# Gate product in column tiles, an earlier first gather of ten row tiles, later logit groups, and attention's loads in parts

**Profiler page.** The page is one execution under the profiler, slowest core; times in us unless marked ns, Lnnn a source line. Parts: engine busy times, 40 slices in busy tenths (PEclk is TensorE's granted clock), DMA queues, the critical chain, the costliest instruction groups (busy, mean ns, idle before and its releaser), DMA issues.

```text
span 449.1 us, 7238 instructions
## 1 busy us (share of the span) xinstructions
PE 423.2 (94%) x2645; PEld 358.9 (80%) x2648; DVE 214.8 (48%) x286; ACT 195.1 (43%) x273; POOL 153.2 (34%) x127
## 2 busy tenths in 40 slices
PE   7798999999999999999499999999999999999993
PEld 4687899987889989778377888888888888888872
DVE  4487704869000687559271632224570272635440
ACT  2335525866112676192061732124782192735450
POOL 3413926000000000006664461122884255463761
PEclk9899968999999999999889999999999999999998
DMA  8999600000042003932648047111097416547100
GB/s 302 373 422 420 269 0 2 0 1 0 13 176 93 1 0 114 425 116 110 225 152 335 25 166 299 47 47 48 23 377 277 193 31 236 203 163 297 34 26 14
DMA packets 15002, 68.03 MB, mean 151 GB/s; under 512 B 2495, under 2 KB 3391, under 8 KB 10496
## 3 DMA queue, kind: packets, MB, share of 16 engines
q1 hardware_dynamic: 11776, 59.14, 33.2%
q0 software_dynamic: 2912, 8.13, 5.5%
q10 hardware_dynamic: 288, 0.41, 0.3%
HBM read 58.49 MB, written 10.49 MB: 154 GB/s over the span
## 4 chain that ended last, share of the span: by engine, by line
PE 80%; DMA 6%; DVE 5%; ACT 3%; issue 2%; POOL 1%; SPq 1%; POOLq 0%; DVEq 0%
PE ps L937 22%; PE ps L939 21%; PE ps L938 21%; DMA kv<-qkv 4%; PE ps L1189 3%; PE ps L1017 2%; PE ps L967 2%; PE ps L985 2%; PE ps L988 2%; DVE wx L863 2%; PE ps L1155 1%; PE ps L1030 1%; DMA xg<-x_early,gnow 1%; DVE cv L740 1%; DVE cv L732 1%
## 5 line engine op out<-in xcount | busy, mean ns | idle before, releaser
L416 POOL TENSOR_TENSOR wx<-raw_w,wx 128x1024 fp32r<-128x1024 f32 x21 | 53.6, 2568 | 14.7 <-ACT wx L560 14.6
L937 PE MATMUL ps<-wx,xT 128*128 128x512 f32 x136 | 54.6, 402 | 1.7 <-issue 1.7
L560 ACT CAST wx<-raw_w 128x1024 fp32r<-128x1024 f32 x56 | 54.8, 1058 | 1.8 <-issue 1.3
L937 PE MATMUL ps<-wx,hT 128*128 128x512 f32 x136 | 54.6, 401 | 0.7 <-POOL wx L416 0.7
L939 PE MATMUL ps<-wx,hT 128*128 128x512 f32 x136 | 53.1, 391 | 0.0
L939 PE MATMUL ps<-wx,xT 128*128 128x512 f32 x136 | 53.1, 391 | 0.0
L938 PE MATMUL ps<-wx,xT 128*128 128x512 f32 x136 | 53.0, 390 | 0.0
L938 PE MATMUL ps<-wx,hT 128*128 128x512 f32 x136 | 52.9, 389 | 0.0
L863 DVE TENSOR_TENSOR wx<-raw_w,wx 128x1024 fp32r<-128x1024 f32 x35 | 44.9, 1332 | 4.4 <-ACT wx L560 3.8
L460 POOL TENSOR_TENSOR bk<-ge 128x240 f32<-128x240 f32 x1 | 0.6, 588 | 129.7 <-DVE ge L825 129.7
L937 PE MATMUL ps<-x,win 128*128 128x384 f32 x128 | 44.3, 346 | 0.0
(11 more groups left out here) (158 smaller groups left out, 822.0 us busy)
## 6 DMA issues: line engine op xcount, KB each, us to landing
raw_w<-w_exp SPq DMA_DIRECT2D x28, 1024.0 KB, 7.2
qk<-qkv SPq DMA_DIRECT2D x7, 768.0 KB, 8.5
kv<-qkv SPq DMA_DIRECT2D x7, 768.0 KB, 10.1
raw_first<-w_exp SPq DMA_DIRECT2D x4, 1024.0 KB, 7.8
x_rows<-x2n SPq DMA_DIRECT2D x12, 256.0 KB, 2.4
x_early<-x2n SPq DMA_DIRECT2D x11, 256.0 KB, 2.1
win_raw<-w_in SPq DMA_DIRECT2D x1, 2048.0 KB, 11.4
woutT<-w_out_t SPq DMA_DIRECT2D x1, 2048.0 KB, 12.4
```

The costliest lines, as they stand in the source:

```text
L416: ins = nc.gpsimd.tensor_tensor(wx[:, slot, 1, c], raw, wx[:, slot, 0, c].bitcast(F32), ALU.subtract)
L560: nc.scalar.copy(wx[:, slot, 0, c], raw).then_inc(wx_hi[w], 1)
L937: mm(o, lh, rl, start=first, stop=False)
```

**Timings so far.**

- time, median of 3 runs: 451.21 us (450.98 to 451.5)
- time of the profiled execution: 451.01 us
- its span: 449.1 us
- TensorE busy: 423.2 us (94%)
- VectorE busy: 214.8 us (48%)
- ScalarE busy: 195.1 us (43%)
- GpSimd busy: 153.2 us (34%)
- mean granted TensorE clock: 0.973 of full speed
- data moved by DMA: 68.03 MB, mean 151 GB/s

**Task.**

```python
# attention: B, H, S, D = 2, 8, 768, 64
state = gamma * state + k[t] (outer) v[t]
y[t] = scale * q[t] @ state
# gated layer: d_model 512, d_ff 1024
h = relu(x @ w_in)
conv_out = sum over k of conv_w[k] * h shifted by k - 1
x2 = (h * sigmoid(conv_out)) @ w_out
# experts: E = 8, F = 1024
logits = x2 @ w_gate
local_gate = sigmoid(x2 @ w_local)
e[s] = argmax(logits[s]) if s == 0 or local_gate[s] < 0.5 else e[s - 1]
out[s] = softmax(logits[s])[e] * (relu(x2[s] @ w1[e]) @ w2[e])
```

**Modification.**

- Attention's loads: pair 1's keys and values come as two loads, its decay constants alone ahead of the values, the other pairs' constants after pair 2's queries and keys; `w_in` comes in four parts, one behind each of pairs 4 to 7. Scores of pair 1 are issued before its updates.
- The gate product is made in two stages: 8 matmuls with the gate weights stationary, four of them in four column groups of TensorE, 512 columns each; ScalarE copies the result to SBUF, and after the first column tile 8 matmuls with a selector matrix sum and turn it.
- The first logit group is issued half a column tile later (within f = 6), the second after the first row tile of k = 3.
- The first gather leaves out the last two row tiles and stands before GpSimd's weight parts of expert 0; one-hot products add both row tiles. All four W2 parts of expert 0 on GpSimd stand between the second and the third gather. The first block's `xT` is made in two halves, and VectorE's third W1 part of expert 1 follows `x_lo(1)` and `h_lo(0)`. Warm-up matmuls before W1: 2, not 6.

Declarations and some waits that only follow from this are left out of the diff.

```diff
@@ -111,7 +111,7 @@
     x2_rows = nc.dram_tensor("x2_rows", (T, DM), F32, kind="Internal").ap()
-    x2_early = nc.dram_tensor("x2_early", (T - P, DM), F32, kind="Internal").ap()
+    x2_early = nc.dram_tensor("x2_early", (T - 2 * P, DM), F32, kind="Internal").ap()
     KB = 1024
@@ -134,6 +134,7 @@
     woutT = at("woutT", [P, KD, FF], F32, 80)
+    wgp = at("wgp", [P, FF], F32, 112)
     hg = at("hg", [P, 2, KF, S], F32R, 112)
@@ -153,6 +154,7 @@
     slot_r = at("slot_r", [BE, S], F32R, 70)
+    oh0 = at("oh0", [P, 2, P], F32, 70)
     ge = at("ge", [P, TT, NG + 1], F32, 73)
...
@@ -292,7 +295,7 @@
         psX0 = ps[:, 4:8, 0:P]
-        psG = bank(7)
+        psW, psG = bank(2, 2), bank(7)
         psL, psLT = ps[:, 6:8, 0:HALF], bank(6)
@@ -321,16 +324,21 @@
             sp.dma_start(qk[0][:, :, HALF:S], qkv[0, :, 0:2, HALF:S]).then_inc(qk_in[0], 16)
-            for i in range(1, B * NP_):
+            sp.dma_start(qk[1][:], qkv[1, :, 0:2, :]).then_inc(qk_in[1], 16)
+            sp.dma_start(kv[1][:, 0, :], qkv[1, :, 2, :]).then_inc(k1_in, 16)
+            sp.dma_start(decay[:, 1], decay_c[:, 1]).then_inc(decay1_in, 16)
+            sp.dma_start(kv[1][:, 1, :], qkv[1, :, 3, :]).then_inc(kv_in[1], 16)
+            for i in range(2, B * NP_):
                 j = i % 4
...
                 sp.dma_start(qk[j][:], qkv[i, :, 0:2, :]).then_inc(qk_in[j], 16)
-                if i == 1:
-                    sp.dma_start(decay[:, 1:], decay_c[:, 1:]).then_inc(decay_in, 16)
+                if i == 2:
+                    sp.dma_start(decay[:, 2:], decay_c[:, 2:]).then_inc(decay_in, 16)
                 sp.dma_start(kv[j][:], qkv[i, :, 2:4, :]).then_inc(kv_in[j], 16)
-                if i == 4:
-                    sp.dma_start(win_raw[:], w_in).then_inc(win_in, 16)
+                if i >= 4:
+                    c = slice(1024 * (i - 4), 1024 * (i - 4) + 1024)
+                    sp.dma_start(win_raw[:, c], w_in[:, c]).then_inc(win_in[i - 4], 16)
                 if i == 5:
@@ -354,7 +362,7 @@
                 sp.wait_ge(x2_out, t + 1)
-                if t < TT - 1:
+                if t < TT - 2:
                     sp.dma_start(x2_early[t * P:(t + 1) * P, :], x2n[:, t % 3, :]).then_inc(x2_stored[t % 3], 16)
...
@@ -463,24 +473,22 @@
             nc.gpsimd.tensor_tensor(pay[:, :, 2, :], bk[:], wide(col[:, C_PT_LO, :]), ALU.mult).then_inc(r_pay, 1)
-            pool.wait_ge(r_rhot, TT // 3)
-            weights_lo(0, 0, 0, (0, 1))
             pool.wait_ge(g_table, 1)
             for j in range(3):
-                pool.wait_ge(x2_stored[j], 32 * ((TT - 2 - j) // 3 + 1))
+                pool.wait_ge(x2_stored[j], 32 * (TT // 3 - (j > 0)))
             nc.gpsimd.tensor_copy(gnow[:], gidx[:, 0:1]).then_inc(g_copied, 1)
...
                 xg[:], None, x2_early, bass.IndirectOffsetOnAxis(gnow[:, 0:1], 0),
-                bounds_check=T - P - 1, oob_is_err=False).then_inc(gathered, 16)
-            weights_lo(1, 0, 0, (0, 1))
+                bounds_check=T - 2 * P - 1, oob_is_err=False).then_inc(gathered, 16)
+            weights_lo(0, 0, 0, (0, 1))
             for j in range(3):
-                pool.wait_ge(x2_stored[j], 32 * (TT // 3) - 16 * (j == 2))
+                pool.wait_ge(x2_stored[j], 32 * (TT // 3) - 16 * (j > 0))
             pool.wait_ge(gathered, 16)
             gather(1)
-            weights_lo(1, 0, 0, (2, 3))
+            weights_lo(1, 0, 0, range(4))
             pool.wait_ge(tables, 1)
...
@@ -531,12 +539,12 @@
                     nc.scalar.copy(x1[:, 0, p, tb:tb + HALF], psY[n % 3]).then_inc(yhi_done, 1)
-                if i == 4:
-                    act.wait_ge(win_in, 16)
                 for n in {4: (0,), 5: (1, 2), 6: (3,)}.get(i, ()):
+                    act.wait_ge(win_in[n], 16)
                     c = slice(1024 * n, 1024 * n + 1024)
                     nc.scalar.copy(win[:, 0, c], win_raw[:, c]).then_inc(wb_hi, 1)
-            act.wait_ge(w2g_mm, 1)
+            act.wait_ge(wg_mm, 1)
+            nc.scalar.copy(wgp[:], psW).then_inc(wgp_done, 1)
             act.wait_ge(wout_in, 16)
@@ -630,8 +638,9 @@
 
-            act.wait_ge(x_first, 1)
-            nc.scalar.copy(xT[:, 0], psX0).then_inc(xT_hi, 1)
+            for n in range(2):
+                act.wait_ge(x_first, n + 1)
+                nc.scalar.copy(xT[:, 0, 2 * n:2 * n + 2], psX0[:, 2 * n:2 * n + 2]).then_inc(x0_hi if n == 0 else xT_hi, 1)
             act.wait_ge(tables, 1)
...
@@ -839,8 +850,9 @@
             dve.wait_ge(r_rhot, TT // 3)
-            v.tensor_scalar(oh0[:], rhot[:, TT - 1, :].bitcast(F32), bk[:, TT - 1, 0:1], None,
-                            ALU.mult).then_inc(oh_done, 1)
+            for n in range(2):
+                v.tensor_scalar(oh0[:, n, :], rhot[:, TT - 2 + n, :].bitcast(F32), bk[:, TT - 2 + n, 0:1], None,
+                                ALU.mult).then_inc(oh_done, 1)
             dve.wait_ge(r_tabs, 1)
...
@@ -897,11 +909,15 @@
             weights_lo(0, 0, 0, (2, 3))
-            dve.wait_ge(xT_hi, 1)
-            nc.vector.tensor_tensor(xT[:, 1], psX0, xT[:, 0].bitcast(F32), ALU.subtract).then_inc(xT_done, 1)
-            weights_lo(0, 1, 1, range(3))
+            for n in range(2):
+                dve.wait_ge(x0_hi if n == 0 else xT_hi, 1)
+                nc.vector.tensor_tensor(xT[:, 1, 2 * n:2 * n + 2], psX0[:, 2 * n:2 * n + 2],
+                                        xT[:, 0, 2 * n:2 * n + 2].bitcast(F32),
+                                        ALU.subtract).then_inc(x0_lo if n == 0 else xT_done, 1)
+            weights_lo(0, 1, 1, (0, 1), True)
             x_lo(1)
             h_lo(0)
+            weights_lo(0, 1, 1, (2,))
             with dve.Fori(0, E - 2, 2) as ee:
...
@@ -999,23 +1015,31 @@
                 values(i, 0)
+                if i + 1 < B * NP_:
+                    scores(i + 1, 0)
                 if i == 0:
                     updates(1)
-                if i + 1 < B * NP_:
-                    scores(i + 1, 0)
                 values(i, 1)
...
 
-            def gate_product():
-
-                pe.wait_ge(made, 2)
+            def gate_first():
+
                 pe.wait_ge(small_in, 32)
                 pe.wait_ge(wt_in, 16)
+                for a in range(2):
+                    for k in range(KD):
+                        last = mm(psW[WG * k:WG * k + WG, 512 * a:512 * a + 512], wgl[:, k, :],
+                                  woutT[:, k, 512 * a:512 * a + 512], start=True, stop=True)
+                last.then_inc(wg_mm, 1)
+
+            def gate_second():
+
+                pe.wait_ge(const_in, 16)
+                pe.wait_ge(wgp_done, 1)
                 for f in range(KF):
-                    for k in range(KD):
-                        last = mm(psG[:, (E + 1) * f:(E + 1) * f + E + 1], woutT[:, k, P * f:P * f + P],
-                                  wgl[:, k, 0:E + 1], start=(k == 0), stop=(k == KD - 1))
+                    last = mm(psG[:, (E + 1) * f:(E + 1) * f + E + 1], wgp[:, P * f:P * f + P],
+                              con[:, C_SEL:C_SEL + E + 1], start=True, stop=True)
                 last.then_inc(w2g_mm, 1)
@@ -1097,7 +1121,24 @@
 
-            gate_product()
+            def last_rows(t, first):
+
+                pe.wait_ge(x2_out, t + 1)
+                pe.wait_ge(oh_done, 2)
+                for k in range(KD):
+                    ins = mm(psX0[:, k, :], x2n[:, t % 3, P * k:P * k + P], oh0[:, t - TT + 2, :], start=first,
+                             stop=not first)
+                    if not first and k % 2 == 1:
+                        ins.then_inc(x_first, 1)
+
+            def first_rows():
+
+                pe.wait_ge(gathered, 16)
+                for k in range(KD):
+                    last = mm(psX0[:, k, :], xg[:, P * k:P * k + P], ident, start=False, stop=False)
+                last.then_inc(xg_free, 1)
+
+            gate_first()
             for b in range(B):
@@ -1114,9 +1155,11 @@
                                          x1[:, 0, k, tb], x1[:, 1, k, tb], k == 0, k == KD - 1)
+                        if f == 6 and a == 0:
+                            logits(b, 0)
                     last.then_inc(hp_done, 1)
-                    if f == 5:
-                        logits(b, 0)
+                    if u == 0:
+                        gate_second()
 
@@ -1127,8 +1170,8 @@
                         x2_part(b, j, k)
-                    if k == 2:
-                        logits(b, 1)
+                        if (k, j) == (3, 0):
+                            logits(b, 1)
                     if k == 4:
@@ -1149,6 +1192,10 @@
                                 inverse()
+                            if (j, k) == (5, 6):
+                                last_rows(TT - 2, True)
+                            if (j, k) == (5, 7):
+                                first_rows()
             def turn_x(g):
@@ -1156,11 +1203,15 @@
             def through_w1(g, slot, later):
-                pe.wait_ge(xT_done, g + 1)
```

(39 more changed lines are left out.)

**After the run.** New time over old: 0.9749, so faster.

The changed kernel took 440.98 us, median of 4 runs (438.3 to 442.01), against 451.36 us (450.98 to 453.25) for the kernel before. The ratio of the two is 0.9749, 95% interval 0.9708 to 0.9791, so about 11 us faster by the ratio (9.4 to 13.2 us) and 10.4 us by the medians; 15.1 us was forecast. The forecast range was 432.5 to 440.5 us: the ratio puts the time at 440.0 us, just inside it, and the median alone lies 0.5 us above it. The profiled execution took 442.01 us, with a span of 440.3 us and a mean granted clock of 0.982 (before: 449.1 us and 0.973); it is the slowest of the four.

The account below looks back on a forecast made before the run. The prediction took TensorE, busy 94% of the span, to bound the kernel. Attention 2.5, gate product 5.4, logits 2.3 and first gather 4.9 sum to 15.1 us, so 436.1 us, range 432.5 to 440.5 us.

Parts of the forecast that it names:

- Gate product: Gate product's 64 records, 9.3 us on the chain, become two stages of 2.0 and 1.9 us: 5.4 us gained.
- Logits: In the logits, TensorE's 2.6 us of waits for VectorE's gated columns nearly go: 2.3 us gained.
- Attention: TensorE's 5.2 us wait in attention for ScalarE's scaled keys shrinks: 1.3 us at pair 1, 1.3 at pair 5, together 2.5.
- pair 2's values still land at 17.3 us: In attention, pair 1's keys come about 2.4 us earlier, but pair 2's values do not, so 1.3 of 2.9 us count.
- wait for pair 5's load: In attention, pair 5's load no longer lies behind the 2 MB of w_in: 1.3 us gained.
- First gather: Before the experts, the gather is issued about 213.5 us, not 217.3, W1 may begin near 221; 4.9 us counted, not 7.
- the third gather behind four weight parts of GpSimd: GpSimd makes all four W2 parts (2.4 us each) first; the gather lands near 237.5 us, needed before at 242.5 us.
- The way to the other side: Three conditions across gate product, attention and experts together give about 453 us; chance of slower 0.01.
- column tiles running one after another: In the gate product, 16 records of 0.49 us each run in sequence, 7.8 us, so 0.4 us more than before.
- the idle stretch before pair 2 lowering the clock: In attention, TensorE's idle stretch before pair 2 drops the granted clock; no separate size given.
- a third gather as late as before: In the expert part, the third gather lands no earlier and experts starve behind it: 3 us.

**Why the prediction was right in direction, at the edge of its range, and 4 to 5 us too high in its gain.**

**Main cause.** The change made the kernel about 11 us faster (ratio 0.9749; 15.1 us was forecast), and the gate product makes up most of it: put alone into the kernel before, it gave 8.4 us by the ratio (0.9813; 443.45 us against 450.8 us). More than half of that is the granted clock, as the trace of the kernel before shows. Before, the product was 64 records of 9 columns in 9.32 us. The clock was at half from 60.0 to 70.1 us, which is 4.5 us of the product and 5.6 us of the column tile behind it, and work at half clock took about twice its time (the column tile's records were 0.32 us apart there, 0.17 us at full clock): about 2.2 + 2.8 = 5.0 us lost. The records at full clock come to 9.32 - 2.2 = 7.1 us, and the two new stages take 3.5 us: 3.5 us saved. Together 8.6 us. In the changed kernel the clock read 1.00 from 57.5 to 70 us.

**Gate product: mechanism right, term too small.** The prediction took the records' times on the chain alone and said 5.4 us. The stages were sized well (3.9 us said, 3.54 us measured). What was missing is that the matmuls of the column tile behind the product, 0.32 us apart before, were running at half clock. The trace of before had it: the records' 0.32 us stood on the chain, and the row of granted clock in 40 slices showed 6 and 8 tenths there. With all 16 wide records in one column group the first stage took 6.98 us instead of 1.85 us and the kernel 449.44 us, 1.3 us under before. So the side-by-side running in four column groups is what makes the stage short. The Trainium skill, "TensorEngine Tiling (Array Packing)", section "Theoretical Speedup", gives up to 4 times for a dimension of at most 32; the trace agrees, with 6.98 / 1.85 = 3.8.

**Logits: right.** 2.3 us were said; the 2.6 us of waits for VectorE's gated columns are all gone from the trace after. This part was not run alone; from the start of the gate product to the last row tile the two traces differ by 10.2 us, of which the gate product's 8.6 us and the added one-hot products' 0.9 us leave 2.5 us for it.

**Attention: the step that failed is "pair 2's values still land at 17.3 us".** Pair 1's keys did come earlier, by 2.1 us (2.4 us said). But pair 2's values landed at about 18.8 us, although no more bytes were queued ahead of them, and the wait for pair 1 (2.9 us) became one of 3.9 us for pair 2. The sum had also put the clock behind that wait at nothing: it was 0.52 from 19.96 to 24.9 us, so that pair 2's updates to pair 3's took 7.4 us where 5.1 us is the steady step. The wait for pair 5's load (1.3 us) did go, but that only made up for a part. Of the 2.5 us forecast nothing came: the gate product began at 55.66 us after and 55.16 us before. With pair 1's loads in pieces and nothing else changed the ratio was 1.0001 [0.9966, 1.0036], which leaves room for at most 1.5 us of gain; `w_in` in four parts was not run alone. The DMA engines were no slower, about 412 to 424 GB/s in both traces. What differs is that 6.56 MB had been moved when pair 2's values landed, 5.94 MB before, and the loads up to and with them are 5.5 MB in both: 0.6 MB more of loads queued behind them had gone first, which at that rate is the 1.5 us. Why they went first is open.

**First gather: the early start came, and all of it was given back.** W1 of the first block began about 2.7 us after the last row tile instead of 11.5 us after it, 8.8 us sooner; about 7.4 us was foreseen. The prediction also named what would take a part of it back, the third gather behind four weight parts of GpSimd. It sized this wrongly in two places, and this is where its 4.9 us were lost. It had that gather land near 237.5 us, 5.0 us ahead of the old time of its turn. In the kernel with the gather part alone its turn came only 1.5 us ahead (240.98 us against 242.52 us), because the gather, issued at 234.45 us, took 6.5 us to land; with the 3.4 us that it takes on quiet DMA engines it would have landed near 237.8 us. And the clock behind the wait, which the sum put at nothing, had its price: after the 5 us wait it was 0.51 for the next 5.6 us in the changed kernel, so that the third block took 15.1 us from turn to turn and not 12.3 us. Alone, this part of the change was worth nothing (ratio 0.9998 [0.9972, 1.0023]).

The changed kernel with two of the four weight parts moved behind the third gather took 435.47 us, 5.5 us less by the medians (4.7 us by the ratios); with GpSimd's order kept and only SyncE's load of expert 1's W2 (2 MB) held back until that gather had landed it took 436.08 us, 4.9 us less by the medians (3.2 us by the ratios), and the gather landed 3.39 us after its issue instead of 6.86 us. So the gain was lost to a gather issued late, into DMA engines filled by a load issued just before it (at 222.2 us; DMA share 1.02 and 423 GB/s from 225.8 to 230.8 us), and to the clock after the wait. The Trainium skill, "DMA: Bandwidth & Descriptors", section "Queues, rings and completion order", says that each DMA engine takes turns between its queue rows packet by packet. The trace of the changed kernel shows such sharing only from 228 to 229.5 us, when the gather's queue moved 0.25 MB beside the loads' 0.35 MB; for the 4 us before that the load's queue alone moved data (1.65 MB from 224 to 228 us), though the gather had been issued at 223.88 us. So the gather's data came only when the load was nine tenths through. What held it until then is open.

**The sum.** By the parts: gate product 8.4, logits 2.6 (from the waits), attention 0, gather 0: 11.0 us, against 451.36 x (1 - 0.9749) = 11.3 us measured. That these agree so closely is partly chance, since the gate product's part alone has an interval of 6.1 to 10.8 us. It was luck, too, that the forecast came as near as it did: the gate product gave about 3 us more than its term, for a reason that the prediction did not see, and this made up for a part of the 7.4 us of attention and gather that did not come. Without it the time would have been near 443 us, above the range.

**The way to the other side** had three conditions. The first, column tiles running one after another (9.7 us for the two stages, 0.4 us more than before), did not happen in the change; where it was forced, the stages took 6.98 + 1.88 = 8.9 us and the kernel was still not slower than before. The second, the idle stretch before pair 2 lowering the clock, did happen, and the third, a third gather as late as before, nearly (1.5 us ahead with the gather part alone): they are the two failed terms above.

**What to carry to other kernels.**

When a run of narrow matmuls is made shorter or wider, read the granted clock of the stretch behind it too: here more than half of the gain lay in the clock, part of it in the next stage's matmuls. When a start is moved earlier, follow each later transfer on the same engine's program to the point where it is needed, and give it the issue-to-landing time beside a large load (6.5 to 6.9 us here), not the quiet one (3.4 us). A wait of TensorE of some 4 to 6 us cost more than itself: in the traces here each was followed by 3 to 6 us at half clock, while one of 2.4 us was followed by none.

**What the runs showed of the hardware that was not expected.**

- TensorE's clock fell to half while the engine was busy throughout, behind 2.3 to 5 us of 9-column matmuls with 128x128 weights (at 57 us in one run, at 60 us in another). The Trainium skill, "TensorE: Matmul & The Clock Gate", section "What's actually happening", says that the gate follows how busy the engine has recently been; the busy share of the profile was 100% here, so that share does not tell when the clock falls.
- The granted clock differs from run to run of one kernel, and the time roughly with it. Of the kernel before, the execution with a span of 447.8 us had a mean clock of 0.978 and that with 451.9 us had 0.965, though 0.972 stood beside 448.0 us and 0.978 beside 448.9 us as well. Where the clock falls can shift too: in two kernels that are the same up to there, it fell in the gate product at 60.0 us and at 59.1 us.
- The load of one tensor landed 1.5 us later when the same bytes ahead of it were cut into more, smaller transfers (18.8 us against 17.3 us). By then 0.6 MB more of the loads queued behind it had been moved (6.56 against 5.94 MB in all). Why is open.
- A gather issued 1.7 us behind a 2 MB load moved no data for about 4 us and landed 6.86 us after its issue; with the load held back it landed in 3.39 us.
